# Sparse attention and two gated layers on one core: other block sizes, a shorter guard for the denominator, and a new order of small steps

## The chip, the cores and the metric

The kernel runs on one core of a Trainium2 chip. The metric is device time in microseconds (us), the median of several executions. The core has five engines with their own instruction queues, which meet by semaphores only: TensorE (PE, its weight loads shown as PEld), VectorE (DVE), ScalarE (ACT), GpSimd (POOL) and SyncE (SP), which here issues DMAs.

## The reference, cut to what matters

```python
# attention: batch 4, 8 heads, 576 positions, head width 64
scores = matmul(q, k.T) / 8
thresh = max(scores, axis=-1) - tau
scores = where(scores >= thresh, scores, -1e9)
scores = scores - max(scores, axis=-1)
attn = exp(scores); attn = attn / (sum(attn, axis=-1) + 1e-9)
x = matmul(attn, v)                       # then heads side by side: 2304 tokens x 512
# layer 1 (512 -> 2048 -> 512)
h = x @ w_in;  x = (h * clip(h + 3, 0, 6) / 6) @ w_out
# layer 2, own weights
h = x @ w_in2; r = maximum(h, 0);  y = (r * r) @ w_out2
```

If rounding leaves no score of a row at or above its threshold, the row becomes an even share over the 576 positions. Such rows are the "empty rows" of the code.

## The kernel before, in words

All products are made in the fast 32-bit form of TensorE. To keep the precision, each operand is split in two: a high part (ACT copies it in the rounded type) and a low part (a subtraction on DVE or POOL). A product is then three matmuls, high times high, high times low and low times high (`three`, L761 to L763).

The 2304 tokens are cut into five blocks (`BLOCKS`, L35). A block goes through attention and then through 64 *units* of the layers, 12 matmuls each: four stages of 16 units (two per layer, since the 2048 hidden channels are made in two halves), of which 8 make hidden channels (gate on ACT and DVE, then the split into `g_hi`, `g_lo`) and 8 multiply back. The moving operand is as wide as the block, 320, 448 or 512 columns. 768 matmuls of a block thus cost time with the block's width.

Attention of a block is cut into *jobs*: a pair of heads, one batch, a run of queries. A job is cut into tiles of 128 queries against all 576 keys. Where the job's length isn't a multiple of 128, one *mixed* tile holds the last 64 queries of both heads; its scores take 8 matmuls where a plain tile takes 4 (`score_tile`, L717). The order for a tile is: scores on PE into PSUM; row maximum and threshold on DVE (L585, L590); exponent on ACT (L470); mask and row sum on DVE (L597). For two tiles together, a *pair*, DVE makes the denominator `den`, its reciprocal `rinv` and `flat`, the share that an empty row gives each key (L604 to L610), from `none_left` and `extra`, which POOL derives from the edge (`empty_rows`, L403). Then ACT normalises each tile (L476), PE transposes it in five matmuls (L741, L743), ACT and DVE split it into high and low (`upper_prob` L485, `lower_prob` L615, L620), and after the last tile of a head PE multiplies by v in nine matmuls (`times_v`, L753 to L756), ACT and DVE add the two halves (L491, L627) and split the result into `x1_hi`, `x1_lo` (L499, L633).

The last 64 of the 576 keys are transposed by a matmul over 128 columns (448 to 575), so rows 64 to 127 of the result hold them; the high part stays in these rows and the low part goes into rows 0 to 63.

The order is written by hand as a list of *ticks*. `SCORE`, `NORM`, `TURN`, `VALUE` and so on give each tile's or head's tick for each step. In the first `LEAD` ticks only block 0's attention runs, with two score buffers; after that each tick holds one unit, and the attention of block n+1 is spread over the 64 ticks of block n. Within a tick each engine has a fixed order of steps. Weights arrive in a ring of four: SP loads unit g+7 at tick g behind a wait for `w_lo_ready`, ACT copies unit g+3 (L464) and POOL makes its low part (L400), three ticks ahead of use.

POOL also makes the low parts of k, q (L382, L387) and v (L394) for every head; SP's next load into the same buffer waits for them. At the start SP issues tau, then k, q, v of head 0, k, q, v of head 1, then the weights. ACT waits for all seven constants, the last of which needs tau.

Of the kernel before, what the change touches and what calls it, by code (L numbers as in the profile page):

```python
# [6 lines left out]
ALU = mybir.AluOpType  # L7
# [19 lines left out]
RING = 4  # L27
BANKS = 3
PROBS = 4
SCALE = 1.0 / 8.0  # L30
SPAN = 448
# [3 lines left out]
BLOCKS = (320, 512, 512, 512, 448)  # L35
# [26 lines left out]
assert max(job.length for job in JOBS) == SPAN  # L62
# [12 lines left out]
LEAD = HEAD_TILES + 10  # L75
# [20 lines left out]
def later(series, lead, busy, odd=(0, 0)):  # L96

    ticks = []
    for t, tick in enumerate(series):
        tick += choose(t, lead, busy) + t % 2 * choose(t, *odd)  # L100
        ticks.append(max([tick] + ticks[-1:]))
    return ticks
# [26 lines left out]
SPLIT_V = [2 if h < 2 else VALUE[h - 2] + choose(FINAL_TILE[h-2], 2, 0) for h in range(HEADS)]  # L129
# [38 lines left out]
def build(nc, q_in, k_in, v_in, weights, tau, yT):  # L168
    with ExitStack() as ctx:
# [33 lines left out]
        none_left = sb("none_left", [P, PROBS])  # L203
        extra = sb("extra", [P, PROBS])
# [35 lines left out]
        k_lo_ready = sem("k_lo_ready")  # L240
        v_lo_ready = sem("v_lo_ready")
# [6 lines left out]
        none_ready = sem("none_ready")  # L248
        extra_ready = sem("extra_ready")
# [34 lines left out]
        def q_slots(h):  # L284

            job = JOBS[h // 2]
            rest = job.length % P
            if h % 2 == 0:
                end = SPAN if rest else SPAN - REM
                return slice(end - job.length, end)  # L290
            first = REM if rest else P
            return slice(first, first + job.length)

        def tile_columns(t, x):
            tile = TILES[t]
            h = 2 * tile.job + x
            if tile.x is None:
                return slice(SPAN - REM, SPAN + REM) if x == 0 else slice(0, P)
            first = q_slots(h).start + tile.part * P if x == 0 else P + tile.part * P
            return slice(first, first + P)  # L300
# [17 lines left out]
        def _(sp):  # L318
            sp.dma_start(tau_in[:], tau.partition_broadcast(P)).then_inc(tau_loaded, 16)

            def load_qk(h):
                job, x = JOBS[h // 2], h % 2
                if h >= 2:
                    sp.wait_ge(k_lo_ready, h - 1)
                    sp.wait_ge(q_lo_ready, h - 1)
                sp.dma_start(k_raw[x][:], k_in[job.batch, 2 * job.pair + x]).then_inc(k_loaded[x], 16)
                sp.dma_start(q_raw[x][:, 0:job.length],
                             q_in[h, :, 0:job.length]).then_inc(q_loaded[x], 16)
# [13 lines left out]
            for h in range(2):  # L342
                load_qk(h)
                load_v(h)
# [28 lines left out]
        def _(pool):  # L373
# [5 lines left out]
            def lower_qk(h):  # L379
                x = h % 2  # L380
# [5 lines left out]
                pool.wait_ge(k_lo_ready, h + 1)  # L386
                nc.gpsimd.tensor_tensor(rows, q_raw[x][D:P, 0:JOBS[h // 2].length], f32(rows),  # L387
                                        ALU.subtract).then_inc(q_lo_ready, 1)
                pool.wait_ge(q_lo_ready, h + 1)
# [13 lines left out]
            def empty_rows(pair):  # L403
# [3 lines left out]
                if pair >= 2:  # L407
                    pool.wait_ge(flat_ready, pair - 1)
# [3 lines left out]
                nc.gpsimd.tensor_scalar(none_left[:, cols], above[:, cols], 0.0, None,  # L412
                                        ALU.is_gt).then_inc(none_ready, 1)
                pool.wait_ge(none_ready, pair + 1)
                nc.gpsimd.tensor_scalar(extra[:, cols], none_left[:, cols], float(S), 1e-9, ALU.mult,
                                        ALU.add).then_inc(extra_ready, 1)

            for tick in range(TICKS):
                if tick < LEAD:
                    for p in SHARE_AT[tick]:  # L420
# [3 lines left out]
                    if tick == LEAD - 3:  # L424
                        for unit in range(3):
                            lower_unit(unit)
                    for h in SPLIT_V_AT[tick]:
                        lower_v(h)
                else:
                    for p in SHARE_AT[tick]:  # L430
                        empty_rows(p)
                    for h in SPLIT_QK_AT[tick]:
                        lower_qk(h)
                    for h in SPLIT_V_AT[tick]:
                        lower_v(h)
                    now = slot_of(tick)
                    if now and now[0] + 3 < len(BLOCKS) * SLOTS:
                        lower_unit(now[0] + 3)

        @block.scalar  # L440
        def _(act):
# [79 lines left out]
            act.wait_ge(consts, 7)  # L521
            nc.scalar.activation(act_t[:, 0, 0:1], half_col[:], ACT.Exp)
            for tick in range(TICKS):
                if tick < LEAD:
                    for h in SPLIT_QK_AT[tick]:
                        upper_qk(h)
                    for h in CORR_AT[tick]:
                        correction(h)
                    for h in SPLIT_V_AT[tick]:
                        upper_v(h)  # L530
                    for t in UPPER_AT[tick]:
                        upper_prob(t)
                    if tick == LEAD - 3:
                        for unit in range(3):
                            upper_unit(unit)
                    for t in NORM_AT[tick]:
                        normalise(t)
                    for t in EXP_AT[tick]:
                        exponent(t)
                    for chunk in CHUNK_AT[tick]:  # L540
                        upper_x(chunk)
                else:
                    before = slot_of(tick - 1)
                    if before and before[2] == 1 and before[3] > FC and before[3] % 2:
                        upper_y(before[0], before[1], (before[3] - FC) // 2)
# [3 lines left out]
                    for h in SPLIT_QK_AT[tick]:  # L549
                        upper_qk(h)  # L550
                    for t in EXP_AT[tick]:
                        exponent(t)
                    for h in CORR_AT[tick]:
                        correction(h)
                    for chunk in CHUNK_AT[tick]:
                        upper_x(chunk)
                    now = slot_of(tick)
                    if now and now[0] + 3 < len(BLOCKS) * SLOTS:
                        upper_unit(now[0] + 3)
                    for t in NORM_AT[tick]:  # L560
                        normalise(t)
                    for h in SPLIT_V_AT[tick]:
                        upper_v(h)
# [7 lines left out]
        def _(dve):  # L571
# [4 lines left out]
            nc.vector.memset(half_col[:], 0.5).then_inc(consts, 1)  # L576
            nc.vector.memset(shift[:, 0:1], 0.0).then_inc(consts, 1)
            dve.wait_ge(tau_loaded, 16)
            nc.vector.tensor_scalar(shift[:, 1:2], tau_in[:], -1.0 / SCALE, None, ALU.mult).then_inc(consts, 1)
            dve.wait_ge(consts, 7)  # L580
# [31 lines left out]

            def lower_prob(t):
# [3 lines left out]
                source = turned[REM:P, 0:P]  # L617
                if TILES[t].x is None:
                    source = source.rearrange("p (x q) -> p x q", x=2)
                nc.vector.tensor_tensor(parts_of(t, p_hi, 0, slice(0, REM)), source,  # L620
                                        f32(parts_of(t, p_hi, 0, slice(REM, P))), ALU.subtract).then_inc(p_lo_ready, 1)
# [51 lines left out]

            for tick in range(TICKS):
# [172 lines left out]
```

## Time and profile before

| what | value |
|---|---|
| median of 3 runs | 1176.69 us (1175.31 to 1181.11) |
| profiled execution, its own time | 1180.94 us |
| its span, first to last instruction | 1179.1 us |
| PE, PEld busy | 1090.3 us (92%), 957.2 us (81%) |
| DVE, ACT, POOL busy | 822.3 us (70%), 781.7 us (66%), 686.2 us (58%) |
| chain that ended last | PE 76%, DVE 16%, ACT 4%, issue 3% |
| granted TensorE clock, mean | 0.972 of full speed |
| DMA | 128.55 MB, mean 109 GB/s |

The busy share is the time with an instruction running over the span. Matmul records overlap, since matmuls are pipelined; what one costs in a row of many is the distance from start to start. The chain is followed back from the last instruction to what released each step.

### The profile page before, as it was taken

The numbers are of one execution on the slowest core, as the hardware profiler recorded it, in microseconds if no ns is written. First come the engines' busy times: TensorE is split into PE (matmuls) and PEld (weight loads), VectorE is DVE, ScalarE is ACT, GpSimd is POOL, SyncE is SP. The second block draws the span as 40 slices with busy tenths as digits, with TensorE's granted clock in tenths as the row PEclk, the third lists the DMA queues.
The fourth block names the chain that finished last, engine by engine and source line by source line (L and its number), as shares of the span: only waits on it lengthen the run. The fifth ranks groups of instructions, "written<-read, shape, count | busy, mean of one in ns | idle before, by whom it ended". The sixth has DMA issues, their size and how long they took to land.

```text
span 1179.1 us, 17415 instructions
## 1 busy us (share of the span) xinstructions
PE 1090.3 (92%) x5776; PEld 957.2 (81%) x5776; DVE 822.3 (70%) x1591; ACT 781.7 (66%) x1370; POOL 686.2 (58%) x734
## 2 busy tenths in 40 slices
PE   4657888788999999999999999999999999999998
PEld 3656878787888877888888878888888888899998
DVE  5885788788586777685868787847687958335533
ACT  5675787678586866685768776847585857445542
POOL 3345676576666665666566656665554644455553
PEclk9787999899999999999999999999999999999999
DMA  4113444344443333434443434344333322433332
GB/s 136 59 60 94 120 142 124 98 121 132 139 121 107 117 107 97 115 112 131 119 122 100 124 100 130 110 142 117 104 96 96 86 72 75 129 110 107 108 108 76
DMA packets 76841, 128.55 MB, mean 109 GB/s; under 512 B 8656, under 2 KB 26064, under 8 KB 76752
## 3 DMA queue, kind: packets, MB, share of 16 engines
q1 hardware_dynamic: 76752, 127.44, 36.8%
q8 instruction: 47, 0.77, 0.3%
q14 instruction: 42, 0.34, 0.1%
HBM read 122.68 MB, written 4.72 MB: 108 GB/s over the span
## 4 chain that ended last, share of the span: by engine, by line
PE 76%; DVE 16%; ACT 4%; issue 3%; POOL 0%; DMA 0%; SPq 0%; ACTq 0%; DVEq 0%; POOLq 0%
PE bank L761 19%; PE bank L763 19%; PE bank L762 19%; PE scores L731 5%; PE turned L743 4%; PE pv L756 3%; PE pv L755 3%; DVE top L585 2%; DVE p_lo L615 2%; DVE g_lo L650 2%; DVE prob L597 2%; DVE edge L590 2%; DVE den L604 2%; DVE flat L610 1%; ACT prob L470 1%
## 5 line engine op out<-in xcount | busy, mean ns | idle before, releaser
L400 POOL TENSOR_TENSOR w_lo<-w_raw,w_hi 128x512 fp32r<-128x512 f32 x320 | 428.9, 1346 | 218.0 <-ACT w_hi L464 214.4
L761 PE MATMUL bank<-x_hi,w_hi 128*128 128x512 f32 (+2 forms) x640 | 244.1, 381 | 9.9 <-DVE x_lo L671 7.4
L761 PE MATMUL bank<-g_hi,w_hi 128*128 128x512 f32 (+2 forms) x640 | 242.2, 378 | 4.2 <-DVE g_lo L650 4.0
L763 PE MATMUL bank<-x_hi,w_lo 128*128 128x512 f32 (+2 forms) x640 | 239.4, 374 | 0.0
L762 PE MATMUL bank<-x_lo,w_hi 128*128 128x512 f32 (+2 forms) x640 | 239.2, 374 | 0.0
L763 PE MATMUL bank<-g_hi,w_lo 128*128 128x512 f32 (+2 forms) x640 | 237.8, 372 | 0.0
L762 PE MATMUL bank<-g_lo,w_hi 128*128 128x512 f32 (+2 forms) x640 | 237.2, 371 | 0.0
L464 ACT ACTIVATE w_hi<-w_raw 128x512 fp32r<-128x512 f32 x320 | 199.7, 626 | 46.0 <-PE bank L763 45.3
L485 ACT ACTIVATE p_hi<-turned 128x640 fp32r<-128x640 f32 x144 | 101.0, 701 | 88.4 <-PE turned L743 88.0
L585 DVE TENSOR_REDUCE top<-scores 128x1 f32<-128x576 f32 x134 | 101.1, 755 | 79.5 <-PE scores L731 78.7
L470 ACT ACTIVATE prob<-scores,edge 128x576 f32<-128x576 f32 x134 | 98.8, 738 | 81.8 <-DVE edge L590 81.0
L650 DVE TENSOR_TENSOR g_lo<-g_raw,g_hi 128x512 fp32r<-128x512 f32 (+2 forms) x160 | 131.9, 824 | 27.0 <-ACT g_hi L513 26.6
L761 PEld LDWEIGHTS bank<-x_hi,w_hi 128*128 128x128 f32 x640 | 123.4, 193 | 26.0 <-DVE x_lo L671 8.9
L761 PEld LDWEIGHTS bank<-g_hi,w_hi 128*128 128x128 f32 x640 | 121.2, 189 | 21.5 <-DVE g_lo L650 7.3
L763 PEld LDWEIGHTS bank<-x_hi,w_lo 128*128 128x128 f32 x640 | 122.7, 192 | 18.0
L597 DVE SCALAR_TENSOR_TENSOR prob<-scores,edge,prob 128x576 f32<-128x576 f32 x134 | 109.3, 816 | 38.4 <-ACT prob L470 37.1
L763 PEld LDWEIGHTS bank<-g_hi,w_lo 128*128 128x128 f32 x640 | 121.0, 189 | 18.0
L762 PEld LDWEIGHTS bank<-x_lo,w_hi 128*128 128x128 f32 x640 | 123.3, 193 | 14.3
L615 DVE TENSOR_TENSOR p_lo<-turned,p_hi 128x512 fp32r<-128x512 f32 x144 | 98.5, 684 | 49.7 <-ACT p_hi L485 49.5
L762 PEld LDWEIGHTS bank<-g_lo,w_hi 128*128 128x128 f32 x640 | 121.4, 190 | 14.3
L476 ACT ACTIVATE prob<-prob,flat,rinv 128x576 f32<-128x576 f32 x144 | 116.8, 861 | 21.9 <-DVE flat L610 21.8
L513 ACT ACTIVATE g_hi<-g_raw 128x512 fp32r<-128x512 f32 (+2 forms) x160 | 93.5, 584 | 42.3 <-DVE g_raw L644 25.7
(65 smaller groups left out, 1786.6 us busy)
## 6 DMA issues: line engine op xcount, KB each, us to landing
w_raw<-weights SPq DMA_DIRECT2D x320, 256.0 KB, 2.7
k_raw<-k_in SPq DMA_DIRECT2D x64, 288.0 KB, 2.8
v_raw<-v_in SPq DMA_DIRECT2D x64, 160.0 KB, 2.2
yT<-y_out SPq DMA_DIRECT2D x12, 256.0 KB, 3.2
q_raw<-q_in SPq DMA_DIRECT2D x16, 160.0 KB, 2.9
q_raw<-q_in SPq DMA_DIRECT2D x16, 128.0 KB, 2.8
q_raw<-q_in SPq DMA_DIRECT2D x8, 224.0 KB, 3.0
q_raw<-q_in SPq DMA_DIRECT2D x8, 192.0 KB, 2.9
```

The lines of the kernel that those rows point to most:

```text
L400: nc.gpsimd.tensor_tensor(w_lo[:, slot], w_raw[:, slot], f32(w_hi[:, slot]), ALU.subtract).then_inc(w_lo_ready, 1)
L464: nc.scalar.activation(w_hi[:, slot], w_raw[:, slot], ACT.Copy).then_inc(w_hi_ready, 1)
L470: nc.scalar.activation(prob[:, t % PROBS].rearrange("p (h s) -> p h s", h=2), scores_of(t), ACT.Exp, bias=edge[:, t % PROBS, 0:1], scale=S ...
L476: nc.scalar.activation(prob[:, i], prob[:, i], ACT.Identity, bias=flat[:, i:i + 1], scale=rinv[:, i:i + 1]).then_inc(prob_ready, 1)
L485: nc.scalar.activation(parts_of(t, p_hi, slice(0, FULL + 1)), turned_as(t, slice(0, P + FULL * P)), ACT.Copy).then_inc(p_hi_ready, 1)
L585: nc.vector.tensor_reduce(top[:, i:i + 1], scores_of(t), AX_XY, ALU.max).then_inc(top_ready, 1)
L597: nc.vector.scalar_tensor_tensor(out=e, in0=scores_of(t), scalar=edge[:, i, 1:2], in1=e, op0=ALU.is_ge, op1=ALU.mult, accum_out=total[:, i ...
L615: nc.vector.tensor_tensor(parts_of(t, p_lo, slice(0, FULL)), turned_as(t, slice(P, P + FULL * P)), f32(parts_of(t, p_hi, slice(1, FULL + 1 ...
L650: nc.vector.tensor_tensor(g_lo[:, k, size], g_raw[:, k % 2, size], f32(g_hi[:, k, size]), ALU.subtract).then_inc(g_lo_ready, 1)
L761: nc.tensor.matmul(out, w_hi[:, slot, i], moving_hi, start=first, stop=False)
L762: nc.tensor.matmul(out, w_hi[:, slot, i], moving_lo, start=False, stop=False)
L763: return nc.tensor.matmul(out, w_lo[:, slot, i], moving_hi, start=False, stop=last)
```

## The change

1. `BLOCKS` is (384, 512, 512, 512, 384). The buffers for q and p are 512 wide, with simpler places for the columns of a job. `LEAD` is the number of block 0's tiles (24 for 20) plus 7 for 10.
2. The guard: DVE makes `den` as `total + 1e-9` with one input and no longer multiplies `flat`. POOL makes `flat` itself, as 1/(S + 1e-9) where the row is empty and 0 elsewhere (two operations for three, one tick earlier). `none_left` and `extra` are gone. ACT's normalisation waits for `flat` and `rinv`; the row maximum waits for `above` of the pair two back.
3. The last transpose takes 64 columns into rows 0 to 63, so high and low change places; rows 64 to 127 of that part of PSUM are set to zero once at the start.
4. First loads: q of both heads and tau on ACT's queue; SP issues k, k, v, v. For the first two heads DVE makes the low parts of k and q (`first_head`), counted by a semaphore of their own.
5. Order within ticks: on ACT, DVE and POOL several steps change places, and some ticks of the schedule move (`VALUE`, `ADD`, `SPLIT_QK` by the new lengths, `SPLIT_V`; turns of successive tiles at least one tick apart behind the lead).

```diff
-SPAN = 448
-BLOCKS = (320, 512, 512, 512, 448)
+SPAN = 512
+BLOCKS = (384, 512, 512, 512, 384)
...
-LEAD = HEAD_TILES + 10
+LEAD = HEAD_TILES + 7
...
-TURN = later(NORM, 1, 1, (1, 2))
+TURN = later(NORM, 1, 1, (1, 2), (0, 1))
-VALUE = later_head([LOWER[FINAL_TILE[h]] for h in range(HEADS)], 1, 1)
+VALUE = later_head([LOWER[FINAL_TILE[h]] for h in range(HEADS)], 2, 1)
-ADD = later_head(CORR, 1, 0)
+ADD = later_head(CORR, 0, 0)
...
-SPLIT_V = [2 if h < 2 else VALUE[h - 2] + choose(FINAL_TILE[h-2], 2, 0) for h in range(HEADS)]
+SPLIT_V = [0 if h < 2 else VALUE[h - 2] + choose(FINAL_TILE[h-2], 3, 0) for h in range(HEADS)]
...
@@ sync
-            sp.dma_start(tau_in[:], tau.partition_broadcast(P)).then_inc(tau_loaded, 16)
...
-                    sp.wait_ge(k_lo_ready, h - 1)
-                    sp.wait_ge(q_lo_ready, h - 1)
+                    if h < 4:
+                        sp.wait_ge(first_lo, 2 * (h - 2) + 2)
+                    else:
+                        sp.wait_ge(k_lo_ready, h - 3)
+                        sp.wait_ge(q_lo_ready, h - 3)
...
-            for h in range(2):
-                load_qk(h)
-                load_v(h)
+            load_qk(0)
+            load_qk(1)
+            load_v(0)
+            load_v(1)
@@ gpsimd, empty_rows
-                if pair >= 2:
-                    pool.wait_ge(flat_ready, pair - 1)
                 nc.gpsimd.tensor_tensor(above[:, cols], edge[:, cols, 1], top[:, cols],
                                         ALU.subtract).then_inc(above_ready, 1)
                 pool.wait_ge(above_ready, pair + 1)
-                nc.gpsimd.tensor_scalar(none_left[:, cols], above[:, cols], 0.0, None,
-                                        ALU.is_gt).then_inc(none_ready, 1)
-                pool.wait_ge(none_ready, pair + 1)
-                nc.gpsimd.tensor_scalar(extra[:, cols], none_left[:, cols], float(S), 1e-9, ALU.mult,
-                                        ALU.add).then_inc(extra_ready, 1)
+                if pair >= 2:
+                    pool.wait_ge(prob_ready, 2 * pair - 2)
+                nc.gpsimd.tensor_scalar(flat[:, cols], above[:, cols], 0.0, 1.0 / (S + 1e-9), ALU.is_gt,
+                                        ALU.mult).then_inc(flat_ready, 1)
@@ gpsimd, a tick behind the lead (after the change)
+                    for p in (SHARE_AT + [[]] * 1)[tick + 1]:
+                        empty_rows(p)
                     for h in SPLIT_QK_AT[tick]:
                         lower_qk(h)
                     now = slot_of(tick)
                     if now and now[0] + 3 < len(BLOCKS) * SLOTS:
                         lower_unit(now[0] + 3)
+                    for h in SPLIT_V_AT[tick]:
+                        lower_v(h)
@@ scalar
+            for h in range(2):
+                act.dma_start(q_raw[h][:, 0:JOBS[0].length], q_in[h, :, 0:JOBS[0].length]).then_inc(q_loaded[h], 16)
+                if h == 0:
+                    act.dma_start(tau_in[:], tau.partition_broadcast(P)).then_inc(tau_loaded, 16)
...
                 act.wait_ge(flat_ready, t // 2 + 1)
+                act.wait_ge(rinv_ready, t // 2 + 1)
@@ vector
+                if t >= PROBS:
+                    dve.wait_ge(above_ready, t // 2 - 1)
                 nc.vector.tensor_reduce(top[:, i:i + 1], scores_of(t), AX_XY, ALU.max).then_inc(top_ready, 1)
...
-                dve.wait_ge(extra_ready, pair + 1)
-                nc.vector.tensor_tensor(den[:, cols], total[:, cols], extra[:, cols], ALU.add).then_inc(den_ready, 1)
+                nc.vector.tensor_scalar(den[:, cols], total[:, cols], 1e-9, None, ALU.add).then_inc(den_ready, 1)
...
                 nc.vector.reciprocal(rinv[:, cols], den[:, cols]).then_inc(rinv_ready, 1)
-                dve.wait_ge(rinv_ready, pair + 1)
-                nc.vector.tensor_tensor(flat[:, cols], rinv[:, cols], none_left[:, cols],
-                                        ALU.mult).then_inc(flat_ready, 1)
...
+            def first_head(h):
+                rows = q_st[h][D:P, q_slots(h)]
+                dve.wait_ge(k_hi_ready, h + 1)
+                nc.vector.tensor_tensor(k_lo[:, h], k_raw[h][:], f32(k_hi[:, h]), ALU.subtract).then_inc(first_lo, 1)
+                dve.wait_ge(q_hi_ready, h + 1)
+                nc.vector.tensor_tensor(rows, q_raw[h][D:P, 0:JOBS[0].length], f32(rows),
+                                        ALU.subtract).then_inc(first_lo, 1)
...
+                    for h in ADD_AT[tick]:
+                        add_halves(h)
                     for p in SHARE_AT[tick]:
                         shares(p)
-                    for h in ADD_AT[tick]:
-                        add_halves(h)
@@ tensor
-                nc.tensor.transpose(turned[:, 0:P], source[:, S - P:S], ident[:])
+                nc.tensor.transpose(turned[0:REM, 0:P], source[:, FULL * P:S], ident[:])
```

In the lead, ACT and POOL now split the first three weight units at tick `LEAD - 3` ahead of the last chunk's steps by the new place of that tick; ACT puts `correction` ahead of the head's splits and `upper_x` ahead of the exponents, and POOL the head's splits ahead of `empty_rows`.

## Rows read from the trace of the kernel before

**Rows 1.** Stretches: start:end, length; busy (count) of PE, PEld, DVE, ACT, POOL; clock; DMA; GB/s.

```profile
0.00:104.70 104.70, 59.00 (x273) 51.43 (x273) 75.16 (x171) 64.61 (x108) 39.22 (x68) 0.83 0.26 80
104.70:320.20 215.50, 182.07 (x1201) 175.70 (x1202) 167.01 (x342) 158.27 (x296) 145.95 (x161) 0.94 0.43 125
320.20:561.20 241.00, 237.09 (x1234) 200.86 (x1233) 176.48 (x345) 168.68 (x296) 153.66 (x162) 0.99 0.40 114
561.20:796.70 235.50, 233.01 (x1202) 197.26 (x1201) 176.26 (x345) 168.47 (x296) 149.97 (x160) 1.00 0.40 119
796.70:1019.80 223.10, 223.10 (x1106) 187.99 (x1106) 160.10 (x306) 147.47 (x246) 118.59 (x124) 1.00 0.32 95
1019.80:1175.60 155.80, 155.63 (x768) 143.91 (x767) 66.69 (x84) 74.21 (x129) 78.85 (x61) 1.00 0.34 105
```

**Rows 2.** Timeline of PE: start us, length us, engine, line, what, count.

```profile
311.07 0.31 PE L761 MATMUL bank<-g_hi,w_hi 128*128 128x320 f32 x1
...
312.39 0.27 PE L741 MATMUL turned<-ident,prob 128*128 128x128 f32 x1
...
313.08 0.30 PE L762 MATMUL bank<-g_lo,w_hi 128*128 128x320 f32 x1
...
1004.14 0.39 PE L763 MATMUL bank<-g_hi,w_lo 128*128 128x512 f32 x1
...
1006.18 0.39 PE L763 MATMUL bank<-g_hi,w_lo 128*128 128x512 f32 x1
...
225.44 0.29 PE L731 MATMUL scores<-k_hi,q_st 128*128 128x288 f32 x1
...
225.85 0.29 PE L731 MATMUL scores<-k_lo,q_st 128*128 128x288 f32 x1
```

**Rows 3.** Waits of TensorE in stage 0: total us, times, longest.

```profile
PEld pv L753 <- DVE p_hi L620: 17.0, 11, 3.2
```

**Rows 4.** The lead: two masks in the timeline of DVE, and one stretch.

```profile
14.17 0.82 DVE L597 SCALAR_TENSOR_TENSOR prob<-bank,edge,prob 128x576 f32<-128x576 f32 x1 [0.81 <-ACT prob L470]
...
87.81 0.82 DVE L597 SCALAR_TENSOR_TENSOR prob<-bank,edge,prob 128x576 f32<-128x576 f32 x1
...
68.00:88.00 20.00, 12.25 (x62) 11.01 (x61) 17.84 (x40) 14.09 (x25) 8.12 (x15) 0.74 0.22 69
```

**Rows 5.** Groups by shape: busy us, mean ns | idle before.

```profile
L610 DVE TENSOR_TENSOR flat<-rinv,none_left 128x2 f32<-128x2 f32 x72 | 39.2, 544 | 2.4
L604 DVE TENSOR_TENSOR den<-total,extra 128x2 f32<-128x2 f32 x72 | 38.7, 538 | 2.5
...
L608 DVE RECIPROCAL rinv<-den 128x2 f32<-128x2 f32 x72 | 12.0, 166 | 2.7 <-DVE den L604 0.3
```

**Rows 6.** Timeline of POOL and of DVE at 206.5 us.

```profile
206.53 1.43 POOL L382 TENSOR_TENSOR k_lo<-k_raw,k_hi 128x576 fp32r<-128x576 f32 x1
...
206.54 1.77 DVE L671 TENSOR_TENSOR x_lo<-y_new,x_hi 128x320 fp32r<-128x320 f32 x1
```

**Rows 7.** Groups by shape: the subtraction for the hidden channels at two widths.

```profile
L650 DVE TENSOR_TENSOR g_lo<-g_raw,g_hi 128x512 fp32r<-128x512 f32 x96 | 79.0, 823 | 4.2 <-ACT g_hi L513 3.8
...
L650 DVE TENSOR_TENSOR g_lo<-g_raw,g_hi 128x320 fp32r<-128x320 f32 x32 | 18.7, 586 | 2.1 <-ACT g_hi L513 2.1
```

**Rows 8.** Timeline at the start.

```profile
5.71 1.40 POOL L382 TENSOR_TENSOR k_lo<-k_raw,k_hi 128x576 fp32r<-128x576 f32 x1 [4.26 <-ACT k_hi L447]
...
7.26 0.86 POOL L387 TENSOR_TENSOR q_st<-q_raw,q_st 64x320 fp32r<-64x320 f32 x1
```

**Rows 9.** Timeline at the end of the lead.

```profile
102.75 0.72 DVE L633 TENSOR_TENSOR x_lo<-x_raw,x_hi 128x320 fp32r<-128x320 f32 x1 [0.54 <-ACT x_hi L499]
103.32 2.52 POOL L400 TENSOR_TENSOR w_lo<-w_raw,w_hi 128x512 fp32r<-128x512 f32 x2 [0.19 <-ACT w_hi L464]
...
104.65 0.64 PE L761 MATMUL bank<-x_hi,w_hi 128*128 128x320 f32 x1 [2.47 <-POOL w_lo L400]
```

**Rows 10.** Timeline of POOL and PE: a weight unit's low part and its first use.

```profile
171.97 1.50 POOL L400 TENSOR_TENSOR w_lo<-w_raw,w_hi 128x512 fp32r<-128x512 f32 x1
...
177.79 0.31 PE L761 MATMUL bank<-x_hi,w_hi 128*128 128x320 f32 x1
```

More of the change, by code:

```diff
@@ L61 @@
 HEADS = 2 * len(JOBS)
-assert max(job.length for job in JOBS) == SPAN
+assert max(job.length + job.length % P for job in JOBS) <= SPAN
 def tiles_of(job, x):
@@ L93, in choose, with later @@
     return lead if tile < HEAD_TILES else busy
-def later(series, lead, busy, odd=(0, 0)):
+def later(series, lead, busy, odd=(0, 0), apart=(0, 0)):
     ticks = []
@@ L100, in later @@
         tick += choose(t, lead, busy) + t % 2 * choose(t, *odd)
-        ticks.append(max([tick] + ticks[-1:]))
+        ticks.append(max(tick, ticks[-1] + choose(t, *apart)) if ticks else tick)
     return ticks
@@ L286, in q_slots @@
             job = JOBS[h // 2]
[L287 to L291, printed above, removed]
+            first = SPAN - job.length if h % 2 == 0 else REM
             return slice(first, first + job.length)
@@ L298, in tile_columns @@
                 return slice(SPAN - REM, SPAN + REM) if x == 0 else slice(0, P)
-            first = q_slots(h).start + tile.part * P if x == 0 else P + tile.part * P
+            first = q_slots(h).start + tile.part * P + (REM if x == 1 and JOBS[tile.job].length % P else 0)
             return slice(first, first + P)
@@ L379, in lower_qk @@
             def lower_qk(h):
+                if h < 2:
+                    return
                 x = h % 2
@@ L423, in _ @@
                         lower_qk(h)
[L424 to L435, printed above, removed]
                     now = slot_of(tick)
@@ L438, in _ @@
                         lower_unit(now[0] + 3)
+                    for h in SPLIT_V_AT[tick]:
+                        lower_v(h)
         @block.scalar
@@ L524, in _ @@
                 if tick < LEAD:
+                    for h in CORR_AT[tick]:
+                        correction(h)
                     for h in SPLIT_QK_AT[tick]:
                         upper_qk(h)
-                    for h in CORR_AT[tick]:
-                        correction(h)
                     for h in SPLIT_V_AT[tick]:
                         upper_v(h)
-                    for t in UPPER_AT[tick]:
-                        upper_prob(t)
                     if tick == LEAD - 3:
@@ L535, in _ @@
                             upper_unit(unit)
+                    for t in UPPER_AT[tick]:
+                        upper_prob(t)
                     for t in NORM_AT[tick]:
                         normalise(t)
+                    for chunk in CHUNK_AT[tick]:
+                        upper_x(chunk)
                     for t in EXP_AT[tick]:
                         exponent(t)
-                    for chunk in CHUNK_AT[tick]:
-                        upper_x(chunk)
-                else:
-                    before = slot_of(tick - 1)
-                    if before and before[2] == 1 and before[3] > FC and before[3] % 2:
-                        upper_y(before[0], before[1], (before[3] - FC) // 2)
+                else:
                     before = slot_of(tick - 1)
@@ L550, in _ @@
                         upper_qk(h)
+                    before = slot_of(tick - 1)
+                    if before and before[2] == 1 and before[3] > FC and before[3] % 2:
+                        upper_y(before[0], before[1], (before[3] - FC) // 2)
                     for t in EXP_AT[tick]:
                         exponent(t)
+                    for chunk in CHUNK_AT[tick]:
+                        upper_x(chunk)
                     for h in CORR_AT[tick]:
                         correction(h)
-                    for chunk in CHUNK_AT[tick]:
-                        upper_x(chunk)
                     now = slot_of(tick)
@@ L559, in _ @@
                         upper_unit(now[0] + 3)
+                    for h in SPLIT_V_AT[tick]:
+                        upper_v(h)
                     for t in NORM_AT[tick]:
                         normalise(t)
-                    for h in SPLIT_V_AT[tick]:
-                        upper_v(h)
                     before = slot_of(tick - 1)
```

45 lines of the change are left out of this document (27 added, 18 removed).

## The prediction, made before the changed kernel was run

> **What bounds the kernel now.** I read the page first: the share of busy time, the clock line and the chain that ended last. TensorE is busy 92% of the span and carries 76% of the chain, DVE 16%. Such averages hide stages, so I cut the trace at the first product of each block [rows 1]: a lead of 104.7 us (attention of block 0 alone), then five stages of 64 ticks, stage n holding the products of block n and the attention of block n+1: 215.5, 241.0, 235.5, 223.1 and 155.8 us. Around the 1175.6 us lie 3.5 us inside the span and 1.8 us outside it.
>
> Next, what TensorE needs in each stage. Its matmul records overlap, so I take start to start: 320 columns 1.32/9 = 0.1467 us, 512 columns 2.04/9 = 0.2267 (0.2275 over more of them), five transposes 0.69 - 0.15 = 0.54, a score matmul 0.41/3 = 0.135 [rows 2]. The last stage is 768 products in 155.8 us, 0.2029 each at 448 columns, with nothing left over: pure TensorE [rows 1]. An attention block of 512 queries without a mixed tile has 128 score matmuls (17.3), 32 transposed tiles (17.3) and 72 pairs of 9-step products whose two widths add up to 512 (about 17): 51.6 us. Eight mixed tiles add 32 score matmuls, 4.3 us. The 448-query block (28 tiles, 4 mixed) needs 17.3 + 15.1 + 14.8 = 47.2. So:
> stage 0: 112.7 + 51.6 = 164.3 needed, 215.5 taken, 51.2 over.
> stage 1: 174.7 + 55.9 = 230.6, 10.4 over. Stage 2: 226.3, 9.2 over.
> stage 3: 174.7 + 47.2 = 221.9, 1.2 over. Stage 4: 155.8, 0 over.
>
> What goes with the excess is DVE's load. Its busy time over TensorE's need is 167.0/164.3 = 1.02, 176.5/230.6 = 0.77, 176.3/226.3 = 0.78, 160.1/221.9 = 0.72, 66.7/155.8 = 0.43 [rows 1]. Stage 0 is narrow (320 columns) yet carries a full attention block, so DVE and ACT cannot keep up; TensorE waits there mostly for DVE's low part of p ahead of the value product, 17.0 us in 11 waits [rows 3]. The lead is DVE's: 17.84 busy of 20 us, and one pair of tiles takes (87.81 - 14.17)/9 = 8.18 us [rows 4].
>
> **The change, part by part.**
> *Blocks.* Products in all are the same 2304 columns. At 384 columns I take the middle of 0.1467 and 0.2029, 0.1748 us, so 134.2 us for 768. Mixed tiles number 16 before and after, but move: 512-query blocks 1 and 3 now have 8 each, block 2 none, 384-query ones none. Attention of 384 queries (24 tiles): 13.0 + 13.0 + 12.6 = 38.6. New needs: stage 0 134.2 + 55.9 = 190.1, stage 1 226.3, stage 2 230.6, stage 3 213.3, stage 4 134.2. The price is four more tiles in the lead.
>
> *Guard and share.* DVE loses, per pair, the `flat` product (0.544) and swaps the two-input `den` (0.538) for a one-input operation. The nearest row is the reciprocal on the same 128x2, 0.166 [rows 5]. Bounds: 0.17 if it behaves so, 0.54 if it behaves like the old `den`. I take 0.17: the reciprocal is one-input and stands right behind `den` in the same traffic. Saved: 0.538 + 0.544 - 0.166 = 0.92 us a pair, 66 us of DVE over 72 pairs. Part of it may reappear, since some of those microseconds were spent waiting for GpSimd and the next two-input operation inherits the wait; the range holds this.
> Such a wait: an `x_lo` of 320 columns that starts 0.01 us behind the 1.43 us `k_lo` of GpSimd takes 1.77 us [rows 6]. The Trainium skill (SBUF — State Buffer, Who interferes with whom) says that a DVE instruction with two SBUF inputs contends with a GpSimd instruction that reads SBUF, and the trace agrees (1.77 us there). The same section counts `tensor_scalar` among the operations that may take a two-port mode and then contend too, which speaks against this change; it is a rival below.
>
> *Stage 0.* DVE after: 167.0 - 16 x 0.92 = 152.3, plus the wider operands. From 320 to 512 columns `g_lo` goes from 586 to 823 ns [rows 7], 0.08 us for 64 columns; about 80 such operations (32 gates, 32 `g_lo`, 16 sums and lowers) add 6 us: 158.4. Over 190.1 that is 0.83. Between the points (0.775, 9.8 over) and (1.02, 51.2 over) a line gives 19: stage 0 = 209.5, -6. Bounds: 198 (excess 8) and 215.5 (no gain).
> *Stages 1 and 2.* DVE 176.4 - 14.7 = 161.7 over 226.3 and 230.6: 0.71 and 0.70, where stage 3 had 1.2 over at 0.72. But some of the 10 us are short chains at stage borders, so I keep 5 each: 231.3 + 235.6 = 466.9 against 476.5, -9.6. Bounds -17 and 0.
> *Stage 3.* 213.3 + 1 = 214.3, -8.8. *Stage 4.* 134.2 + 1 (the chain from the first layer's sum to `x_lo`, which has less product to hide behind) = 135.2, -20.6.
>
> *Lead.* Twelve pairs for ten. A pair costs 8.18 now; less 0.92 it is about 7.3 (DVE's own busy share 0.89 x 8.18 - 0.92 = 6.4 is the floor, 8.18 the ceiling). Eleven periods of 7.3 are 80.3 against nine of 8.18, 73.6: +6.7. Floor -3, ceiling +16.4.
> Start: the low halves of the first two heads move from GpSimd, 1.40 + 0.86 us before the first scores [rows 8], to DVE; `k` is no longer behind tau on SP's queue, `q` comes by ACT's. At `g_lo`'s rate a 576-column subtraction is under 0.9 us and the half-size one under 0.7, so the first scores come 1 to 2 us sooner, but the second head's two subtractions now stand before the next row maximum on DVE: net -1, bounds -2 and +0.5.
> Tail: `x_lo` of the last chunk ends at 103.47 (102.75 + 0.72), yet the first product starts at 104.65, when the first `w_lo` (begun 103.32) is done, because the three weight units are split after it [rows 9]. The new order splits them a tick before, in ACT's and GpSimd's idle time: -1.1. The last normalisation no longer waits for `flat`: -0.9. Two value products of 384 columns instead of 320: +0.9. Sum -1.1. Lead: 104.7 + 6.7 - 1 - 1.1 = 109.3, +4.6.
>
> *What costs nothing.* The 64-column transpose still streams 128 columns of the identity; only its weight load shrinks, which lies beside matmuls (0, at best -5). The maximum's wait for `above` concerns a pair two back, done ticks before; behind it stand ACT's exponent and the mask, so a late one would show. ACT's added wait for `rinv` ends where the old one for `flat` had not yet. `add_halves` ahead of `shares` holds the reciprocal until the correction is there, a few tenths when TensorE is late. Turns at least a tick apart and `v` splits behind the weights have three or more ticks of room by the schedule. SP waits for four heads on the new semaphore that DVE raises, earlier than GpSimd did.
>
> **Sum.** +4.6 - 6 - 9.6 - 8.8 - 20.6 = -40.4. The profiled execution goes from 1180.9 to about 1140.5; the median shown is 4.25 below it, so 1176.7 - 40.4 = 1136.3 us.
>
> **Rivals.**
> A. DVE's relief buys nothing: a pair stays at 8.18 and stages 0 to 2 at their times, as chains of latency and not load set them. For: the waits in rows 3 are latencies; against: stages with the same tick order have no excess at lower load. Then +16.4 - 2.1 in the lead, 0, 0, -8.8, -20.6: -15, 1162 us.
> B. Slower. GpSimd now waits for the edge of the next tick's tile before it splits this tick's heads and weights. Place: `w_lo`. A late pair of splits costs a tick (3.3 us) plus the head's `k_lo` and `q` part, 1.43 + 0.80. Now a `w_lo` that begins at 171.97 and ends at 173.47 is used at 177.79, 4.3 us of room [rows 10]; 3.3 + 2.2 - 4.3 = 1.2 us lost at each of the 60 pairs behind the lead would be +72: 1208. It decides from 40.4/60 = 0.67 us a pair. Against: the late one has to be late in both ways at once, the head's split was in the same queue already, and GpSimd is busy 64 to 68% in these stages.
> C. The new `den` still fights for the port and costs 0.54: 0.37 us a pair back, 11 x 0.37 = 4.1 in the lead, 16 x 0.37 = 5.9 of DVE in stage 0, worth 0.031 x 169 = 5.2: 1146 us. For it stands the long `x_lo` of [rows 6]; against it the reciprocal, 0.166 in the mean over all 72. By the Trainium skill's section named above, this is what the two-port mode would do.
>
> **How the numbers follow.** Forecast 0.70, A 0.11, B 0.08, C 0.11. Low end: lead, stage 0 and stages 1 and 2 all at their floors (-5, -17.5, -17) give -69, 1108; all at once is unlikely, so 1115. High end: A, 1162. Less than 2 in 10 is outside. About 0.5% is what a measurement of this kernel can tell from no change. Faster by more than that: all but B and a small mix of A with a weak B: 0.89; same 0.04; slower 0.07.
>
> **What would show it.** In the profile after: last stage 134 to 136 us with 0.175 us from start to start; `den` at 0.17 us and no `flat` on DVE; mask to mask of a pair 7.3 us in the lead, first product at about 109; stage 0 at 205 to 213 with fewer waits of the value product. The forecast is wrong if a pair stays over 8 us, if stage 0 is over 216, or if TensorE waits for `w_lo` more than a few us in all.

## The result and the profile after

The changed kernel takes 1159.8 us in the median (1158.7 to 1161.63) against 1177.8 for the one before; the ratio is 0.9842, with a 95% interval of 0.9828 to 0.9856. It is faster by 18.0 us in the medians, 18.6 by the ratio. Forecast were 40 us, and a time of 1136: the direction came out, the gain is less than half of what was forecast.

The profiled execution (1161.63 us, span 1159.8) in the stretches of [rows 1], cut again at the first product of each block; columns as there:

```profile
0.00:114.60 114.60, 69.57 (x293) 61.79 (x294) 80.41 (x191) 72.35 (x117) 35.45 (x57) 0.81 0.24 73
114.60:334.10 219.50, 201.38 (x1233) 194.45 (x1233) 167.53 (x330) 162.82 (x298) 146.74 (x147) 0.97 0.42 124
334.10:567.50 233.40, 230.33 (x1203) 192.66 (x1202) 176.25 (x329) 170.23 (x296) 148.59 (x145) 1.00 0.40 119
567.50:808.10 240.60, 237.03 (x1234) 200.12 (x1233) 177.73 (x329) 169.12 (x296) 147.99 (x144) 0.99 0.39 115
808.10:1023.10 215.00, 214.73 (x1055) 179.92 (x1054) 140.65 (x264) 138.38 (x234) 113.06 (x106) 1.00 0.34 98
1023.10:1156.60 133.50, 133.26 (x769) 132.91 (x767) 59.67 (x84) 70.67 (x129) 78.61 (x61) 1.00 0.42 122
```

DVE's column is the surprise: 167.5 us in stage 0 where 158.4 were forecast, and 176.3 and 177.7 in the next two, no less than before. The same stretches beside the forecast, in us. The last column is of experiment e1 below, which differs from the changed kernel in one small operation:

| stretch | before | forecast | after | after, with a cheap `den` (e1) |
|---|---|---|---|---|
| lead | 104.7 | 109.3 | 114.6 | 109.7 |
| stage 0 | 215.5 | 209.5 | 219.5 | 206.8 |
| stage 1 | 241.0 | 231.3 | 233.4 | 232.7 |
| stage 2 | 235.5 | 235.6 | 240.6 | 240.6 |
| stage 3 | 223.1 | 214.3 | 215.0 | 214.6 |
| stage 4 | 155.8 | 135.2 | 133.5 | 133.5 |

The groups by shape that answer to [rows 5] and [rows 7] (busy us, mean ns, idle before):

```profile
L650 DVE TENSOR_TENSOR g_lo<-g_raw,g_hi 128x512 fp32r<-128x512 f32 x96 | 82.2, 857 | 9.8 <-ACT g_hi L510 9.5
...
L650 DVE TENSOR_TENSOR g_lo<-g_raw,g_hi 128x384 fp32r<-128x384 f32 x64 | 59.3, 927 | 20.8 <-ACT g_hi L510 20.6
...
L607 DVE TENSOR_SCALAR den<-total 128x2 f32<-128x2 f32 x72 | 46.1, 641 | 2.3
...
L611 DVE RECIPROCAL rinv<-den 128x2 f32<-128x2 f32 x72 | 11.9, 166 | 2.5
```

The guard with one input, which was to cost 0.17 us, costs 0.641 in the mean, more than the two-input sum that it replaced (0.538). The timeline of GpSimd and DVE shows when:

```profile
30.56 1.42 POOL L381 TENSOR_TENSOR k_lo<-k_raw,k_hi 128x576 fp32r<-128x576 f32 x1 [0.78 <-ACT k_hi L443]
...
30.92 1.08 DVE L607 TENSOR_SCALAR den<-total 128x2 f32<-128x2 f32 x1
...
206.08 1.30 POOL L399 TENSOR_TENSOR w_lo<-w_raw,w_hi 128x512 fp32r<-128x512 f32 x1
207.20 0.20 DVE L607 TENSOR_SCALAR den<-total 128x2 f32<-128x2 f32 x1
...
252.21 1.42 POOL L381 TENSOR_TENSOR k_lo<-k_raw,k_hi 128x576 fp32r<-128x576 f32 x1
252.25 1.41 DVE L607 TENSOR_SCALAR den<-total 128x2 f32<-128x2 f32 x1
```

Read the ends, not the starts. `den` ends at 32.00 where GpSimd ends at 31.98, at 207.40 where it ends at 207.38, at 253.66 where it ends at 253.63. Two elements per partition take 1.41 us if they start just behind a 1.42 us subtraction of GpSimd, 0.20 if they start near its end. This is the rule and not the exception: of the 72, 48 take over 0.25 us, and 45 of these end within 0.06 us of the end of a GpSimd operation. The reciprocal right behind takes 165 to 168 ns in all 72. It isn't short because `den` has done the waiting for it: in e1 below, where `den` doesn't wait, it takes the same.

The start of the execution, which answers to [rows 8]:

```profile
1.17 0.46 ACTq L521 DMA_DIRECT2D tau_in<-tau  x1
...
6.73 0.15 DVE L581 TENSOR_SCALAR shift<-tau_in 128x1 f32<-128x1 f32 x1 [5.45 <-DMA tau_in<-tau]
6.92 0.20 ACT L523 ACTIVATE act_t<-half_col 128x1 f32<-128x1 f32 x1 [3.50 <-DVE shift L581]
7.03 0.67 ACT L443 ACTIVATE k_hi<-k_raw 128x576 fp32r<-128x576 f32 x1
...
9.30 0.58 PE L744 MATMUL scores<-k_hi,q_st 128*128 128x288 f32 x1 [9.30 <-DVE q_st L680]
```

The same two steps in the kernel before:

```profile
4.94 0.68 ACT L447 ACTIVATE k_hi<-k_raw 128x576 fp32r<-128x576 f32 x1 [0.64 <-DMA k_raw<-k_in]
...
8.37 0.58 PE L731 MATMUL scores<-k_hi,q_st 128*128 128x288 f32 x1 [8.37 <-POOL q_st L387]
```

Tau, issued at 1.17 behind head 0's q, is there only at 6.7. It holds ACT's first copy of k to 7.03, so the gain of the faster subtractions is spent before it is made: the first scores come at 9.30 us, 0.9 later than before.

### The profile page after: what moved, and what is told of

Read it like the earlier page. It is cut to its first block, busy times and chain, and to the rows that moved or that the text cites. A ratio compares the mean times of both kernels' runs of the same rounds, so it can differ in the third digit from the quotient of the medians.

```text
span 1159.8 us, 17479 instructions
## 1 busy us (share of the span) xinstructions
PE 1086.6 (94%) x5776; PEld 961.9 (83%) x5776; DVE 802.8 (69%) x1524; ACT 783.6 (68%) x1370; POOL 670.4 (58%) x658
## 4 chain that ended last, share of the span: by engine, by line
PE 73%; DVE 14%; issue 5%; ACT 4%; POOL 3%; DMA 0%; ACTq 0%; POOLq 0%; DVEq 0%
PE bank L774 19%; PE bank L776 19%; PE bank L775 18%; PE scores L744 5%; PE turned L756 4%; PE pv L769 3%; PE pv L768 3%; DVE top L589 2%; DVE p_lo L615 2%; DVE g_lo L650 2%; DVE prob L601 2%; DVE den L607 2%; ACT prob L473 2%; DVE edge L594 1%; POOL w_lo L399 1%
## 5 line engine op out<-in xcount | busy, mean ns | idle before, releaser
L774 PE MATMUL bank<-x_hi,w_hi 128*128 128x512 f32 (+1 forms) x640 | 240.7, 376 | 9.6 <-DVE x_lo L671 7.4
L774 PE MATMUL bank<-g_hi,w_hi 128*128 128x512 f32 (+1 forms) x640 | 240.0, 375 | 5.6 <-DVE g_lo L650 5.5
L776 PE MATMUL bank<-x_hi,w_lo 128*128 128x512 f32 (+1 forms) x640 | 237.4, 371 | 0.0
L776 PE MATMUL bank<-g_hi,w_lo 128*128 128x512 f32 (+1 forms) x640 | 236.8, 370 | 0.0
L775 PE MATMUL bank<-x_lo,w_hi 128*128 128x512 f32 (+1 forms) x640 | 236.8, 370 | 0.0
L775 PE MATMUL bank<-g_lo,w_hi 128*128 128x512 f32 (+1 forms) x640 | 236.2, 369 | 0.0
L406 POOL TENSOR_TENSOR above<-edge,top 128x2 f32<-128x2 f32 x72 | 25.5, 355 | 295.6 <-DVE edge L594 295.6
L650 DVE TENSOR_TENSOR g_lo<-g_raw,g_hi 128x512 fp32r<-128x512 f32 (+1 forms) x160 | 141.6, 885 | 30.6 <-ACT g_hi L510 30.1
```

Of the source, the lines that this page charges most:

```text
L650: nc.vector.tensor_tensor(g_lo[:, k, size], g_raw[:, k % 2, size], f32(g_hi[:, k, size]), ALU.subtract).then_inc(g_lo_ready, 1)
L774: nc.tensor.matmul(out, w_hi[:, slot, i], moving_hi, start=first, stop=False)
L775: nc.tensor.matmul(out, w_hi[:, slot, i], moving_lo, start=False, stop=False)
L776: return nc.tensor.matmul(out, w_lo[:, slot, i], moving_hi, start=False, stop=last)
```

## The experiments

Ratios are against the kernel before, on the same chip, with the 95% interval; the changed kernel's own is 0.9842. The diffs are cut to what matters.

**e1: `den` as a reduction.**

```diff
-        total = sb("total", [P, PROBS])
+        total = sb("total", [P, PROBS, 2])
...
+            nc.vector.memset(total[:, :, 1:2], 1e-9).then_inc(consts, 1)
...
-                nc.vector.tensor_scalar(den[:, cols], total[:, cols], 1e-9, None, ALU.add).then_inc(den_ready, 1)
+                nc.vector.tensor_reduce(den[:, cols], total[:, cols], AX_X, ALU.add).then_inc(den_ready, 1)
```

The mask writes its row sum into the first of the two columns.

> Changed kernel, but den is made by a reduction over two columns, the row sum and a constant 1e-9, in place of the tensor_scalar. Theory P (port): the tensor_scalar holds or waits for the SBUF port pair shared with GpSimd, as its end times coincide with the ends of GpSimd's operations (0.64 us in the mean); a reduction does not. Then den takes 0.17 to 0.20 us, DVE's busy time falls from 803 to about 775, a pair in the lead costs 7.3 us for 7.7, and the time falls by 6 to 12 us, to about 1151. Rival I (inheritance): the wait moves to the next two-input operation (edge, g_lo) and the time stays within 2 us of 1160. Rival L (latency): DVE's busy time falls by the full 30 us, but the periods stay, within 2 us of 1160.

Measured: 1142.8 us, ratio 0.9687 (0.9673 to 0.9701), 17 us below the changed kernel (18 by the ratios). The group of `den`, and the lead and stage 0 of this kernel:

```profile
L609 DVE TENSOR_REDUCE den<-total 128x2 f32<-128x4 f32 x72 | 11.2, 156 | 2.3
```

```profile
0.00:109.70 109.70, 65.30 (x293) 57.47 (x294) 78.16 (x192) 72.08 (x117) 34.53 (x57) 0.85 0.25 76
109.70:316.50 206.80, 196.90 (x1233) 190.70 (x1233) 155.28 (x330) 162.68 (x298) 148.22 (x147) 0.99 0.46 132
```

DVE's busy time falls from 802.8 to 770.2 us. The port theory stands and its effect is larger than expected. Inheritance falls: `g_lo` and `edge` nearly keep their means (884 and 367 ns for 857 and 379), and the time is gone. Latency falls where the time was lost: the lead is 4.9 us shorter and stage 0 12.7. It holds for stages 1 to 3, which are only 0.7, 0.0 and 0.4 us shorter, though DVE has 4.9, 8.7 and 4.4 us less to do in them.

Not all of the 12.7 us is waiting. The rows of stage 0 show the same 1233 matmuls busy for 196.9 us at a granted clock of 0.99, where the changed kernel has 201.4 at 0.97. So some 4.5 us of the gain, an estimate from these two rows, is TensorE running at the lower of its two levels for less of the stage. The other 8.2 us are its pauses, 9.9 us for 18.1.

**e8: `den` as two one-column `tensor_scalar` operations.**

```diff
-                nc.vector.tensor_scalar(den[:, cols], total[:, cols], 1e-9, None, ALU.add).then_inc(den_ready, 1)
+                for c in range(cols.start, cols.stop):
+                    last = nc.vector.tensor_scalar(den[:, c:c + 1], total[:, c:c + 1], 1e-9, None, ALU.add)
+                last.then_inc(den_ready, 1)
```

> Changed kernel with den as two tensor_scalar operations of one column each. Theory (the port is taken in a mode for an even number of elements, or halves of the outer dimension): a single column does not wait, 0.1 to 0.17 us each, time 1143 to 1147. Rival (every tensor_scalar between SBUF operands takes the port): the first waits as before, 0.6 us in the mean, time 1159 to 1163.

Measured: 1143.8 us, ratio 0.9699 (0.9678 to 0.972). The operation by its line (count, shortest, median and longest ns):

```profile
L608 DVE TENSOR_SCALAR den<-total x144: 133/145/155, 17.5 to 982.3; 128x1 f32<-128x1 f32 x144
```

None of 144 waits, and the time is the one expected if a single column stays clear. The same operation on the same tensors contends with two columns and doesn't with one.

**e10: the two-input form put back**, a sum with a column that holds 1e-9, all else changed.

```diff
+        guard = sb("guard", [P, PROBS])
...
+            nc.vector.memset(guard[:], 1e-9).then_inc(consts, 1)
...
-                nc.vector.tensor_scalar(den[:, cols], total[:, cols], 1e-9, None, ALU.add).then_inc(den_ready, 1)
+                nc.vector.tensor_tensor(den[:, cols], total[:, cols], guard[:, cols], ALU.add).then_inc(den_ready, 1)
```

> Changed kernel with den as a two-input addition (row sum plus a column that holds 1e-9), so that only the form of the guard is undone. Theory: both forms wait for GpSimd alike, so den takes 0.55 to 0.7 us in the mean as the one-input form does, and the time stays within 2 us of 1160: the guard's new form gained nothing. Rival (the one-input form is a little better or worse): 1163 or more, or 1157 or less.

Measured: 1158.0 us, ratio 0.9819 (0.9798 to 0.9841), `den` 596 ns. The interval overlaps that of the changed kernel, and `den` is shorter than with one input (641 ns): the one-input form gained nothing.

**e2 and e3: the blocks alone, and all but the blocks.**

```diff
e2, on the kernel before:
-BLOCKS = (320, 512, 512, 512, 448)
+BLOCKS = (384, 512, 512, 512, 384)
...
-assert max(job.length for job in JOBS) == SPAN
+assert max(job.length for job in JOBS) <= SPAN
e3, on the changed kernel:
-BLOCKS = (384, 512, 512, 512, 384)
+BLOCKS = (320, 512, 512, 512, 448)
```

> The kernel before with blocks of 384, 512, 512, 512, 384 and nothing else. By my account of stages: last stage -22, stage 3 -8, stages 1 and 2 about 0, lead +16 (two more pairs of 8.2 us), stage 0 +4 to +8: about 1168 to 1177, ratio 0.992 to 1.000. Rival (all of the gain is the blocks'): 1160, ratio 0.984.

> The changed kernel with the old blocks of 320, 512, 512, 512, 448: all of the change but the blocks. By my account: lead shorter by 4 to 6 us (0.47 us a pair, a shorter tail, a later start), stage 0 by 5 to 10, others by 0 to 5: about 1163 to 1168, ratio 0.988 to 0.992. Rival (the small steps gain nothing, as their waits are inherited by others): 1177, ratio 1.00.

Measured: e2 1164.2 us, 0.9869 (0.9855 to 0.9883), better than expected and short of the rival. In its lead a pair costs 7.8 us for 8.2. The likely reason, which no run separates, is that 384-query jobs have no mixed tiles; I had missed that. e3 1163.2 us, 0.9849 (0.9829 to 0.9868), at the edge of the expected times and better than the expected ratios. By the ratios the parts gain about 15 and 18 us alone, and both together 18.6: behind the waiting `den` the new blocks were worth next to nothing.

**e9: e3 with the reduction.** The edits of e1 and e3 together.

> The kernel with den as a reduction, with the old blocks of 320, 512, 512, 512, 448. The new blocks alone gave 0.9869, all but the blocks 0.9849, both together 0.9842: 13 us less than their product. If the waiting den ate it (it cost more where block 0 and stage 0 have the new widths), the reduction makes the parts additive: 0.9687/0.9869 = 0.9816, 1157. If the parts overlap for another reason, the old blocks with the reduction are as much faster than with the tensor_scalar as the new ones were (17 us): 0.971, 1145.

Measured: 1153.5 us, 0.9787 (0.9767 to 0.9807), between the two that were expected. Given the reduction, the new blocks are worth 0.9687/0.9787 = 0.990; given the waiting `den`, 0.9842/0.9849 = 0.999; on the kernel before, 0.987. With the reduction the blocks are worth about what they are on the kernel before; the 0.003 between the two lies within the intervals. So the clash ate most of what is missing.

**e13 and e6: GpSimd's empty-rows work in the tick of its pair**, with the `tensor_scalar` (e13) and with the reduction (e6).

In the lead and behind it:

```diff
-                    for p in (SHARE_AT + [[]] * 1)[tick + 1]:
+                    for p in SHARE_AT[tick]:
                         empty_rows(p)
```

> The kernel with den as a reduction (0.9687 of before, 1142.8 us), with GpSimd's work on empty rows put back to the tick of its pair. Theory: waiting a tick earlier costs little, since TensorE waits for w_lo only 3.2 us in all with it: put back, the time stays within 3 us of 1143. Rival B (GpSimd's early wait delays w_lo and the k, q splits): 5 us or more faster, 1138 or less, with less clash on g_lo and edge.

> Changed kernel (tensor_scalar den) with GpSimd's empty-rows work in the tick of its pair. If the early wait is what lines GpSimd's splits up with den, den falls from 0.64 us in the mean to 0.5 or less and the time by more than the 2 us that the same edit gave with the reduction: 1150 to 1155. If the clash of den has nothing to do with it: den stays at 0.55 to 0.7, and 1157 to 1160.

Measured: e6 1140.7 us, 0.9676 (0.9656 to 0.9696), 2 us below e1 in the median, with overlapping intervals. e13 1147.1 us, 0.9737 (0.9713 to 0.9761), about 12 us better than the changed kernel and 3 us better than the best that was expected. `den` and stage 0 in e13:

```profile
L607 DVE TENSOR_SCALAR den<-total 128x2 f32<-128x2 f32 x72 | 36.6, 508 | 2.3
```

```profile
113.90:324.20 210.30, 197.51 (x1234) 191.90 (x1234) 158.09 (x330) 163.02 (x298) 144.72 (x146) 0.98 0.45 130
```

This is the second half of the cause. Waiting a tick early hurts TensorE hardly at all by a late `w_lo`; in the changed kernel its waits for it are 3.1 us in all, over four times:

```profile
PEld bank L774 <- POOL w_lo L399: 3.1, 4, 1.0
```

In e6 and e13 these waits are gone, yet e6 gains 2 us at the most. The same edit is worth 12 us beside the `den` that waits and 2 beside the one that doesn't, so 10 of the 12 go by way of `den`. How is less clear. The edit moves GpSimd's subtractions in time; `den` ends with one of them 42 times of 72 for 45, so it is caught about as often and waits less when it is. No run shows which step of GpSimd does it. DVE is busy 775.7 us in e13, 27 less than in the changed kernel, of which `den` itself is 9.5; `edge` (319 ns for 379) and `g_lo` (811 and 860 for 857 and 927) give most of the rest. Those two by themselves are worth little: e6 shortens them as well and has 16 us less of DVE than e1, for the 2 us above.

**e4: tau first on ACT's queue.**

```diff
+            act.dma_start(tau_in[:], tau.partition_broadcast(P)).then_inc(tau_loaded, 16)
             for h in range(2):
                 act.dma_start(q_raw[h][:, 0:JOBS[0].length], q_in[h, :, 0:JOBS[0].length]).then_inc(q_loaded[h], 16)
-                if h == 0:
-                    act.dma_start(tau_in[:], tau.partition_broadcast(P)).then_inc(tau_loaded, 16)
```

> Changed kernel with tau issued first on ACT's queue, ahead of q of both heads. Theory: tau came 5.5 us after its issue, behind k and q, and held ACT's first copy to 7.03 us; first on its queue it lands at about 4 us, as before, the first copy starts at about 4.9 when k has landed, the first scores at about 7.3 for 9.30, and the kernel is 1.5 to 2.2 us faster, 1158. Rival: the queues share the transfer engines, tau lands late in any place beside k and q, or DVE's two subtractions for head 1 swallow the gain: within 0.5 us of 1160.

Measured: 1158.4 us, 0.9823 (0.9805 to 0.984); the interval overlaps the changed kernel's. In the trace the first scores do come sooner, by 1.2 us where 2 were expected:

```profile
0.74 0.41 ACTq L518 DMA_DIRECT2D tau_in<-tau  x1
...
5.52 0.15 DVE L580 TENSOR_SCALAR shift<-tau_in 128x1 f32<-128x1 f32 x1 [4.24 <-DMA tau_in<-tau]
...
8.12 0.58 PE L743 MATMUL scores<-k_hi,q_st 128*128 128x288 f32 x1 [8.12 <-DVE q_st L679]
```

The first product is 1.0 us sooner (113.6). Tau lands 4.8 us after its issue where it took 3.2 at the head of SP's queue in the kernel before.

**e7, e11, e12: towards a better kernel.** e7 is e1 with tau first and with the edge in two one-column operations:

```diff
-                nc.vector.scalar_tensor_tensor(out=edge[:, i], in0=coef[:], scalar=top[:, i:i + 1], in1=shift[:],
-                                               op0=ALU.mult, op1=ALU.add).then_inc(edge_ready, 1)
+                nc.vector.tensor_scalar(edge[:, i, 0:1], top[:, i:i + 1], -SCALE, None, ALU.mult)
+                nc.vector.tensor_scalar(edge[:, i, 1:2], top[:, i:i + 1], shift[:, 1:2], None, ALU.add).then_inc(edge_ready, 1)
```

> The kernel with den as a reduction, tau first on ACT's queue, and the edge made by two tensor_scalar operations of one column each in place of one two-input operation. If a single column leaves the shared port alone, each takes about 0.15 us at all times, edge falls from 0.37 to 0.30 in all and its first half, which the exponent needs, comes sooner: with tau's 1 us, 1139 to 1141. If a single column takes the port as the pair did, the edge costs 0.5 us or more in the mean and the time is 1143 to 1150.

Measured: 1140.7 us, 0.9674 (0.9654 to 0.9694). The two operations take 153 to 156 and 202 to 207 ns in all 144, so a single column doesn't wait here either. Their sum, 358 ns, is hardly below the 367 of the one operation, and `g_lo` at 512 columns rises from 884 to 971 ns, which reads as the edge's wait inherited in part. e11 is e7 with GpSimd's work in its own tick behind the lead (in the lead it stays a tick early, as e6's lead was 1.5 us longer).

> den as a reduction, tau first, the edge in two one-column operations, and GpSimd's empty-rows work in its own tick behind the lead (a tick early within it). Parts added: 1142.8 less 2 (tau, edge) less 3 to 4 (stages 0 to 3 of the own-tick run): 1136 to 1138. If the two gains come from the same clashes: 1140.

Measured: 1136.7 us, 0.9642 (0.9622 to 0.9662), as expected. e12 is e11 with head 1's first subtractions between the first edge and the first mask:

```diff
-                    if tick < 2:
-                        first_head(tick)
+                    if tick == 0:
+                        first_head(0)
...
                         threshold(t)
+                    if tick == 0:
+                        first_head(1)
```

> As the last, with DVE's two subtractions for head 1 put between the first edge and the first mask, where DVE waits 0.8 us for ACT's exponent. Theory: they are 1.3 us of DVE ahead of the second maximum; 0.8 us of them goes into the wait, and the time is 0.5 to 1 us less than e11. Rival: the first mask moves back by the rest and nothing is gained.

Measured: 1135.7 us, 0.9633 (0.961 to 0.9656). The first mask comes 0.6 us later and the second 0.8 sooner, but the lead ends only 0.1 us sooner: as the rival had it, nothing is gained that can be measured. e11 and e12 are equal within their intervals, and both beat the changed kernel by 2%.

## Why the prediction was wrong, step by step

- **The step that failed is the price of `den`.** I took the reciprocal's 0.17 us as the nearest row and 0.54 as the upper bound. It is 0.641, above both. The saving was 0.44 us a pair, not 0.92. The reciprocal was the wrong neighbour: one input isn't what keeps an operation off the port. This was rival C, to which I gave 0.11 and 1146 us. Its mechanism is what happened. Its price was low: with the cheap form (e1) the lead is 4.9 us shorter (4.1 priced) and stage 0 12.7 (5.2 priced). The forecast had named 216 us for stage 0 as a sign of being wrong, and stage 0 took 219.5. The Trainium skill's rule cited in the forecast (SBUF — State Buffer, Who interferes with whom) speaks of `tensor_scalar` in a two-port mode, where whichever starts second fully blocks, and the trace agrees (1.41 us against GpSimd's 1.42). The Trainium skill's VectorE: DVE Perf Modes (What auto-detection actually checks) ties that mode to a single source and a destination in SBUF with outermost dimensions, not counting those of one, that are even or equal. Read so, two columns qualify and a single one has no dimension to meet the condition; e8 agrees: 641 ns in the mean with two, 133 to 155 ns always with one. The runs show who waits for whom; that the thing waited for is a port is the Trainium skill's account.
- **Rival B had the step right and the mechanism wrong.** I priced GpSimd's early wait as a late `w_lo`, and TensorE's waits for that are 3.1 us. It cost 12 us all the same (changed kernel against e13), and at most 2 with the reduction. So the two misses are one: the clash of `den` with GpSimd's subtractions. With both gone (e6) 19 of the 23 us between forecast and result are back.
- **Stage 0.** DVE's load was mis-sized, the rule was not. Load over TensorE's need, on the line of the forecast, gives 217.8 us for the measured 167.5 (219.5 taken), 207.0 for e1's 155.3 (206.8), 219 for e2's 169.1 (218.3), 209.5 for e13's 158.1 (210.3), 212.7 for e3's 164.9 (210.4). e9 is off by 5.5 (199 for 193.8). Of the 9.1 us of load too much, `den` is 8.7. The line holds more than load: the sum had no term for the clock, which was 0.94 and 0.99 at the line's two points and so is priced in it unseen.
- **Lead.** Forecast 109.3, measured 114.6. First pair's second mask at 16.4 instead of 13.2: 2.1 us of it is ACT's first copy at 7.03 for 4.94, which waited for tau; 84.8 us for eleven pairs (16.4 to 101.21) instead of 80.3, of which e1 returns 4.6; the tail 13.4 instead of 15.8, the one gain of the lead that came out larger. In e1 a pair costs 7.29 us against 7.3 forecast, but that is luck: the new blocks alone bring 8.18 to 7.79 (e2), which I had not counted, and the small operations bring 0.50 and not 0.92.
- **Blocks.** Stage 3 at 215.0 for 214.3 and stage 4 at 133.5 for 135.2 came out: the 384-column pace is 133.5/768 = 0.1738 us for 0.1748. This is 30 us of gain in these two stages, against some 14 that the wider first block costs in the lead and stage 0 of e2. Here the reasoning held, not only the numbers.
- **Stages 1 and 2.** I kept 5 us of excess each. Stage 1 has 7, stage 2 has 10, and it still has 10 in e1 where DVE is busy 169.0 us and not 177.7. So the load is not its cause, and this term (5 us) is unexplained by it. Part is a dip of the clock behind a wait at the border between the layers, seen in e1's stage 2 where TensorE waited 1.86 us for `x_lo` (busy 8.14 of the second 10 us):

```profile
659.00:669.00 10.00, 10.00 (x60) 8.69 (x59) 6.86 (x15) 6.54 (x12) 5.51 (x6) 1.00 0.36 102
669.00:679.00 10.00, 8.14 (x36) 6.76 (x35) 6.40 (x11) 5.63 (x11) 3.35 (x3) 0.83 0.37 111
```

  The granted clock falls to 0.83 of full speed over ten microseconds, so TensorE ran a third of them at the lower of its two levels, 1.2 GHz, behind that pause. It costs under 2 us; the rest stays open.
- **Rival A** falls for the lead and stage 0, which get shorter with DVE relieved (e1). For stages 1 and 2 it is what e1 shows: 0.7 and 0.0 us.
- **The low end of the range** counts the lead's floor as -5, where its own terms give -3 - 2 - 1.1 = -6.1. Nothing hangs on it.

## What to carry to other kernels

Price a small VectorE operation by how it behaves while GpSimd runs, and read its longest time and not only its mean: where its ends fall on the ends of GpSimd's operations, it has waited for them. Here a `tensor_scalar` of two columns between SBUF operands was no way out of that; a reduction, or one column at a time, was. And a step moved on GpSimd may cost nothing by its own lateness and much, as here, by what its neighbours then wait for.

## What the runs showed of the hardware that I had not expected

- A `tensor_scalar` of 128x2 in 32 bits took up to 1.465 us behind GpSimd's operations, and 0.168 at the least; with 128x1 it took 133 to 155 ns in 144 of 144; a `tensor_reduce` of 128x4 to 128x2 136 to 160 ns in 72 of 72, the reciprocal 165 to 168 ns in 72 of 72.
- Making `den` 0.485 us shorter a pair, 35 us of DVE in all, moved the kernel by 17 us, though DVE was busy only 69% of the span. Another 16 us of DVE (e6 against e1), in `g_lo` and `edge`, moved it by 2 at the most.
- A small load issued behind another on a second queue, beside two of k, landed 5.5 us after its issue, and 4.8 at the head of that queue.
